# Expert remainders of up to 32 tokens taken out of the 128-token tiles and put, in plain fp32, between steps of the last stage

## The chip, the cores and the metric

The program runs on one core of one Trainium2 chip. Its engines work side by side and meet only at semaphores: TensorE (matmuls; PE in the profile, its weight loads PEld), VectorE (DVE), ScalarE (ACT), GpSimd (POOL) and SyncE (SP), which issues most of the DMAs. The metric is the device time of one execution in microseconds; lower is better.

## What is computed

Three parts follow each other: a windowed attention, a mixture of experts where each token goes to one expert, and a dense feed-forward layer. The change concerns the second and third.

```python
# x: 2304 tokens x 512, out of the attention
logits = x @ w_gate + modality_bias[modality_id]
e_idx = np.argmax(logits, axis=1)                 # one of 8 experts
for e in range(8):                                # w1[e]: 512x1024, w2[e]: 1024x512
    mask = e_idx == e
    h = np.maximum(x[mask] @ w1[e], 0.0)
    out[mask] = gate_w[mask, None] * (h @ w2[e])
# last part: 2304 tokens, 512 -> 2048 -> 512
h = out @ w_in
g = np.where(h >= 1, h, np.where(h <= -1, 0.0, (h + 1) ** 2 / 4))
return g @ w_out
```

With the inputs used here the router sends 19, 1735, 3, 0, 540, 6, 0 and 1 tokens to the eight experts.

## The kernel before, in words

All of it is one program written out by hand for each engine, with counting semaphores; nothing reorders it. **Attention** fills the first 166 us. **Routing** (DVE lines 1209 to 1282) counts the tokens of each expert, gives each token a slot in an order sorted by expert, and stores the list `token_by_slot` and the gates `gate_by_slot` in DRAM.

**The expert stage** (`tile`, one on each engine, called from a loop over the experts) works on tiles of 128 slots. An expert has `ceil(tokens / 128)` tiles, so that 19 tokens, or 1, take a whole one: 1, 14, 1, 0, 5, 1, 0, 1, together 23. For a tile, POOL gathers 128 rows of x (`who`, `xt`), PE transposes them (line 792), multiplies with w1 (`h_part`), transposes h (line 821) and multiplies with w2 (`y_part`); ACT copies y out and stores it to `y_sorted` (line 1030) as the next tile begins. Precision is kept by splitting each operand in a high and a low fp32r part, so that each product takes three matmuls (`three`, lines 809 to 811): 24 for h and 24 for y, all 128 by 128 by 512. The first tile of an expert is longer than the others: ACT and DVE split its new weights then (lines 1014, 1018, 1286, 1291). SP loads an expert's w1 when the expert before has split its own, and w2 likewise; both come as 2 MB in four DMAs into `raw1` and `raw2`.

**The last stage** takes 6 groups of 384 slots (`group`, lines 877 to 907 on PE). A group has 16 steps f. In a step PE makes one 128-column piece of h (12 matmuls of 384 columns, into `u_bank`), DVE and ACT shape it (lines 1351, 1097, 1098, 1355, 1109, 1359), and PE adds the piece of two steps earlier to the output (9 matmuls of 512 columns, into banks 4 to 6). In steps 10, 11, 12 PE transposes the y rows of the group that follows (line 875, banks 0 and 1 by turns). ACT and DVE also split w_out into `wo_h` and `wo_l` during steps 1 to 6 of the first group. The groups stand in a loop of three passes of two groups. SP loads group g+1 while group g runs (`load_group`), and POOL scatters the finished rows to the output (line 611).

At the handover between the two stages SP stores the gates (line 454), loads half of w_out (line 446), waits until the last tile but one is stored, and loads the first group (lines 449, 451); DVE scales it with the gates (line 1338), and PE transposes it.

## Time and profile before

| | us |
|---|---|
| median of 3 runs | 950.2 (949.96 to 951.97) |
| the profiled execution, own time | 950.35 |
| its span, first to last instruction | 948.7 |
| PE busy | 858.4 (90%) |
| DVE busy | 444.3 (47%) |
| ACT busy | 407.7 (43%) |
| POOL busy | 77.4 |

The times of the profile count from the start of the span, and the program's own time is 1.65 us more than the span. A matmul record is longer than its distance to the next one, since matmuls overlap in the array; the distance between starts is what counts. A plain fp32 matmul shows as two records (the 48 calls of line 633 as 96), an fp32r matmul or a transpose as one.

### The profile page before, as it was taken

Reading aid. Unit: us, or ns where it says so; the run is one execution under the profiler, and the core shown is the slowest. Engines: PE = TensorE matmul, PEld = TensorE weight load, DVE = VectorE, ACT = ScalarE, POOL = GpSimd, SP = SyncE. Lnnn points to the kernel's source line nnn. Section 1 sums busy time; section 2 is a strip of 40 time slices with the busy share of each in tenths; the row PEclk is TensorE's granted clock in tenths of the full one; section 3 lists DMA queues with packets and bytes.
Section 4 is the critical chain, followed back from the end, with each engine's and each line's share of the span. In section 5 each row is a group of like instructions: output and inputs, shape, how many; then the busy total and the mean of one; then the engine's idle time right before and its main releaser. Section 6 shows DMA issues by size and latency. Waiting matters only on the chain.

```text
span 948.7 us, 15272 instructions
## 1 busy us (share of the span) xinstructions
PE 858.4 (90%) x5150; PEld 749.7 (79%) x5151; DVE 444.3 (47%) x842; ACT 407.7 (43%) x760; POOL 77.4 (8%) x124
## 2 busy tenths in 40 slices
PE   6998997069999999989985999999999999999994
PEld 5888896046888888768854889998999999999993
DVE  3878776645222222552264454444443443453441
ACT  4767775045222222542263454434443443443441
POOL 3020000001111111101100000100101001001001
PEclk9999998569999999989997899999999999999997
DMA  8977731557211111363179100200100100101000
GB/s 164 236 140 197 192 87 51 98 203 279 75 44 42 35 44 44 123 221 121 43 204 213 50 1 1 68 1 0 66 0 21 45 0 33 33 0 64 2 0 33
DMA packets 86013, 77.70 MB, mean 82 GB/s; under 512 B 59808, under 2 KB 64416, under 8 KB 85472
## 3 DMA queue, kind: packets, MB, share of 16 engines
q1 hardware_dynamic: 74304, 54.48, 21.3%
q0 software_dynamic: 5904, 16.54, 6.0%
q10 hardware_dynamic: 5776, 6.30, 2.5%
q8 instruction: 17, 0.28, 0.1%
q14 instruction: 12, 0.10, 0.0%
HBM read 60.76 MB, written 16.54 MB: 81 GB/s over the span
## 4 chain that ended last, share of the span: by engine, by line
PE 72%; DVE 8%; ACT 6%; issue 6%; DMA 5%; ACTq 1%; DVEq 1%; POOLq 0%; another core or an unknown queue 0%; SPq 0%; POOL 0%
PE bank L809 20%; PE bank L811 20%; PE bank L810 20%; PE bank L709 3%; PE bank L821 2%; DMA y_sorted<-y_sb 2%; PE bank L737 1%; DMA token_by_slot<-sorted_tok 1%; PE bank L875 1%; DVE mx L1136 1%; ACT KT L949 1%; PE bank L699 1%; PE bank L792 1%; ACT win_h L961 1%; DVE w_l L1286 1%
## 5 line engine op out<-in xcount | busy, mean ns | idle before, releaser
L1097 ACT ACTIVATE above<-bank,minus 128x384 f32<-128x384 f32 x96 | 55.8, 582 | 169.8 <-DVE ramp L1351 169.8
L809 PE MATMUL bank<-wo_h,g_h 128*128 128x512 f32 x288 | 114.2, 396 | 0.3 <-DVE g_l L1359 0.2
L811 PE MATMUL bank<-wo_h,g_l 128*128 128x512 f32 x288 | 113.6, 395 | 0.0
L810 PE MATMUL bank<-wo_l,g_h 128*128 128x512 f32 x288 | 113.4, 394 | 0.0
L1296 DVE TENSOR_TENSOR hT_l<-bank,hT_h 128x512 fp32r<-128x512 f32 x46 | 31.7, 690 | 151.0 <-ACT hT_h L1022 151.0
L1355 DVE TENSOR_TENSOR ramp<-ramp,above 128x384 f32<-128x384 f32 x96 | 53.6, 559 | 103.7 <-ACT ramp L1098 103.7
L809 PE MATMUL bank<-w_h,xT_h 128*128 128x512 f32 x184 | 78.2, 425 | 13.2 <-DVE w_l L1286 13.2
L1351 DVE TENSOR_SCALAR ramp<-bank 128x384 f32<-128x384 f32 x96 | 53.3, 555 | 58.0 <-PE bank L811 58.0
L809 PE MATMUL bank<-w_h,hT_h 128*128 128x512 f32 x184 | 76.7, 417 | 1.7 <-DVE hT_l L1296 1.7
L1359 DVE TENSOR_TENSOR g_l<-ramp,g_h 128x384 fp32r<-128x384 f32 x96 | 53.6, 559 | 51.2 <-ACT g_h L1109 51.2
L811 PE MATMUL bank<-w_h,xT_l 128*128 128x512 f32 x184 | 74.4, 404 | 0.0
L810 PE MATMUL bank<-w_l,xT_h 128*128 128x512 f32 x184 | 74.3, 404 | 0.0
L1109 ACT ACTIVATE g_h<-ramp 128x384 fp32r<-128x384 f32 x96 | 50.4, 525 | 51.7 <-DVE ramp L1355 45.0
L811 PE MATMUL bank<-w_h,hT_l 128*128 128x512 f32 x184 | 72.2, 392 | 0.0
L810 PE MATMUL bank<-w_l,hT_h 128*128 128x512 f32 x184 | 72.0, 391 | 0.0
L809 PE MATMUL bank<-yT_a,win_h 128*128 128x384 f32 x192 | 65.9, 343 | 1.4 <-DVE yT_a L1344 1.4
L811 PE MATMUL bank<-yT_a,win_l 128*128 128x384 f32 x192 | 65.7, 342 | 0.0
L810 PE MATMUL bank<-yT_a,win_h 128*128 128x384 f32 x192 | 65.5, 341 | 0.0
L811 PE MATMUL bank<-yT_b,win_l 128*128 128x384 f32 x192 | 64.8, 338 | 0.0
L809 PE MATMUL bank<-yT_b,win_h 128*128 128x384 f32 x192 | 64.7, 337 | 0.0
L810 PE MATMUL bank<-yT_b,win_h 128*128 128x384 f32 x192 | 64.5, 336 | 0.0
L811 PEld LDWEIGHTS bank<-wo_h,g_l 128*128 128x128 f32 x288 | 54.0, 188 | 11.7
(199 smaller groups left out, 1665.6 us busy)
## 6 DMA issues: line engine op xcount, KB each, us to landing
raw<-in_moe_w SPq DMA_DIRECT2D x48, 512.0 KB, 5.9
y_sorted<-y_sb ACTq DMA_DIRECT2D x24, 256.0 KB, 2.0
yraw<-y_sorted SPq DMA_DIRECT2D x7, 768.0 KB, 4.6
qn<-in_q SPq DMA_DIRECT2D x32, 144.0 KB, 3.2
kn<-in_k SPq DMA_DIRECT2D x32, 144.0 KB, 3.6
win_raw<-in_moe_w_in SPq DMA_DIRECT2D x4, 1024.0 KB, 7.8
wout_raw<-in_moe_w_out SPq DMA_DIRECT2D x8, 512.0 KB, 11.7
vn<-in_v SPq DMA_DIRECT2D x16, 144.0 KB, 3.4
```

Source lines behind the costliest of these rows:

```text
L699: pe.matmul(dst[0:nq, 0:nt * nk].rearrange("p (t c) -> p t c", t=nt), ident16[0:nq, 0:nq], mask, start=True, stop=False)
L709: last = pe.matmul(dst[0:nq, i * nk:(i + 1) * nk], QT[u % 2][:, q0:q0 + nq], KT[u % 2][rows][:, k0:k0 + nk], start=False, stop=(i == nt - 1))
L809: pe.matmul(dst, ah, bh, start=start, stop=False)
L810: pe.matmul(dst, ah, bl, start=False, stop=False)
L811: return pe.matmul(dst, al, bh, start=False, stop=stop)
L821: last = pe.transpose(bank[3 + half_][:, j * P:(j + 1) * P], h_sb[:, c * P:(c + 1) * P], ident)
L1097: nc.scalar.activation(above[f % 2], u_bank[f % 3][:, 0:TG], ACT.Relu, bias=minus1).then_inc(r_done, 1)
L1109: nc.scalar.activation(g_h[f % 2], ramp[f % 2], ACT.Copy).then_inc(gh_done, 1)
L1296: nc.vector.tensor_tensor(hT_l[:, cs, :].rearrange("p c t -> p (c t)"), bank[3 + half_][:, :], hT_h[:, cs, :].rearrange("p c t -> p (c t)" ...
L1351: nc.vector.tensor_scalar(ramp[f % 2], u_bank[f % 3][:, 0:TG], -1.0, 1.0, ALU.max, ALU.min).then_inc(c_done, 1)
L1355: nc.vector.tensor_tensor(ramp[f % 2], ramp[f % 2], above[f % 2], ALU.add).then_inc(g_done, 1)
L1359: nc.vector.tensor_tensor(g_l[f % 2], ramp[f % 2], g_h[f % 2].bitcast(f32), ALU.subtract).then_inc(gl_done, 1)
```

## The change

An expert now has `floor((tokens + 95) / 128)` tiles, so a rest of up to 32 tokens has none. For these inputs that gives 0, 14, 0, 0, 4, 0, 0, 0: 18 tiles. The rests (19, 0, 3, 0, 28, 6, 0 and 1 tokens) are put behind all tiles in the sorted order; where they start is written to the table for each expert. The routing got more DVE operations for that.

For each of the 8 experts, with tokens left or not, a block of 32 rows is computed within the last stage in plain fp32. The output columns are cut in four, and each quarter goes to its own 32 columns of the array (`lane`). `small_hidden`: 4 by 4 matmuls with 32 weight columns and 256 moving ones. `small_transposed`: 2 transposes. `small_out`: 8 by 4 matmuls with 32 weight columns and 128 moving ones. They all use bank 0. The block of expert n comes at steps 10, 12, 14 of group n/2 for even n, and at steps 2, 4, 6 of the group after for odd n. DVE clamps h in between (`hs`), ACT copies the transposed h (`hsT`) and y (`ys`).

The weights of a block, 2 MB for w1 and 2 MB for w2, share one 16 KB region per partition, the one that `wout_raw1` used: `sw1` of block n is loaded when block n-1 has its output, `sw2` when block n has its h. The two gathers of x for the blocks follow those of the tiles. The last group is loaded after the last block is stored.

The y transposes moved to steps 12, 13, 14, all to bank 1, and fall away in the last group. The loop of the last stage is written out on every engine.

```diff
+SR = 32
+SLANES = P // SR
+SF, SD = F1 // SLANES, DM // SLANES
+Y_STEP = 12
...
+        sw1 = at(STAGE, "sw1", [P, KD, F1], f32, 16 * KB)
+        sw2 = at(STAGE, "sw2", [P, KF1, DM], f32, 16 * KB)
+        xTs = at(MASKS, "xTs", [P, 2, KD, P], f32, 0)
...
+        def small_at(g, f, phase):
+
+            n = 2 * g + (f - phase) // 8 - 1
+            return n if (f - phase) % 8 == 0 and 0 <= n < E else None
...
+            sp.wait_ge(pad_st, 80)
+            for n in range(E):
+                row = small_row(n)
+                sp.dma_start(who_s[n // SLANES][n % SLANES * SR:(n % SLANES + 1) * SR, :], tok_dram[bass.ds(row, SR), :],
+                             allow_slow_non_contiguous=True).then_inc(who_s_in, 16)
...
+            for g in range(NG - 2):
+                sp.wait_ge(yt_tr, 3 * g + 3)
+                sp.wait_ge(out_free, g + 1)
+                load_group(g + 1)
+                for n in (2 * g, 2 * g + 1):
+                    if n == 0:
+                        sp.wait_ge(wo_lo, 8)
+                    else:
+                        sp.wait_ge(sy_done, n)
+                    load_sw1(n)
+                    if n:
+                        store_small(n - 1)
+                    sp.wait_ge(sh_done, n + 1)
+                    load_sw2(n)
+            store_small(E - 1)
+            sp.wait_ge(yt_tr, 3 * (NG - 1))
+            sp.wait_ge(out_free, NG - 1)
+            sp.wait_ge(sy_st, 16 * SLANES * E)
+            load_group(NG - 1)
...
+            def small_hidden(n):
+
+                pe.wait_ge(sw1_in, 64 * (n + 1))
+                if n:
+                    pe.wait_ge(sy_ev, n)
+                s, rows = n // SLANES, slice(n % SLANES * SR, (n % SLANES + 1) * SR)
+                for c in range(KD):
+                    for lane in range(SLANES):
+                        last = pe.matmul(bank[0][lane * SR:(lane + 1) * SR, 0:SF], xTs[:, s, c, rows], sw1[:, c, lane * SF:(lane + 1) * SF],
+                                         start=(c == 0), stop=(c == KD - 1))
+                last.then_inc(sh_done, 1)
...
+            def small_out(n):
+
+                pe.wait_ge(sht_ev, n + 1)
+                pe.wait_ge(sw2_in, 64 * (n + 1))
+                for c in range(KF1):
+                    part = c // (SF // P)
+                    for lane in range(SLANES):
+                        last = pe.matmul(bank[0][lane * SR:(lane + 1) * SR, 0:SD], hsT[:, c % (SF // P), part * SR:(part + 1) * SR],
+                                         sw2[:, c, lane * SD:(lane + 1) * SD], start=(c == 0), stop=(c == KF1 - 1))
+                last.then_inc(sy_done, 1)
...
-                    if f in (10, 11, 12):
-                        y_transposed(g2 * 6 + (3 * i + 3 + f - 10), g2 * 2 + (i + 2), bank[(i + 1 + f - 10) % 2], f - 10)
+                        if small_at(g, f, 2) is not None:
+                            small_hidden(small_at(g, f, 2))
+                        if small_at(g, f, 4) is not None:
+                            small_transposed(small_at(g, f, 4))
+                        if small_at(g, f, 6) is not None:
+                            small_out(small_at(g, f, 6))
+                    if g < NG - 1 and Y_STEP <= f < Y_STEP + 3:
+                        y_transposed(3 * g + 3 + f - Y_STEP, g + 2, bank[1], f - Y_STEP)
...
-            then(nc.vector.tensor_scalar(ti[:, 0, :], tf[:, 0, :], float(P - 1), None, ALU.add))
+            then(nc.vector.tensor_scalar(ti[:, 0, :], tf[:, 0, :], float(P - 1 - SR), None, ALU.add))
...
+            then(nc.vector.scalar_tensor_tensor(placed, tf[:, 1, :], float(P), tf[:, 0, :], ALU.mult, ALU.min))
+            nc.vector.tensor_tensor(limit, start, placed, ALU.add)
+            then(nc.vector.tensor_tensor_scan(ends, ones_f[:, 0:E], placed, 0.0, ALU.mult, ALU.add))
+            nc.vector.tensor_tensor(shift, ends, limit, ALU.subtract)
+            then(nc.vector.tensor_tensor(beyond, slot, spread(limit, NR), ALU.is_ge))
+            then(nc.vector.scalar_tensor_tensor(down, ends, tf[:, 8, E - 1:E], shift, ALU.subtract, ALU.add))
+            nc.vector.tensor_tensor(slot, slot, spread(shift, NR), ALU.add)
+            then(nc.vector.tensor_tensor(beyond, beyond, spread(down, NR), ALU.mult))
+            then(nc.vector.tensor_tensor(slot, slot, beyond, ALU.subtract))
```

Two places show how the instructions stand. First PE, in step 10 of the first group before; `yT_a` and `win` are the first product's operands, `yraw` the rows of the next group, `wo` and `g` the second product's:

```order
L809 MATMUL bank<-yT_a_100,win_h 128x384
L810 MATMUL bank<-yT_a_101,win_h 128x384
L811 MATMUL bank<-yT_a_100,win_l 128x384
L871 REGISTER_ALU
L873 REGISTER_ALU
L875 MATMUL bank<-ident,yraw 128x128 x4
L895 REGISTER_ALU
L809 MATMUL bank<-wo_h_88,g_h_107 128x512
L810 MATMUL bank<-wo_l_89,g_h_107 128x512
L811 MATMUL bank<-wo_h_88,g_l_109 128x512
```

And PE in the same step of the changed kernel (`sw_139` is `sw1`):

```order
L864 MATMUL bank<-yT_a_100,win_h 128x384
L865 MATMUL bank<-yT_a_101,win_h 128x384
L866 MATMUL bank<-yT_a_100,win_l 128x384
L934 MATMUL bank<-sw_139,xTs 32x256 x16
L864 MATMUL bank<-wo_h_88,g_h_107 128x512
L865 MATMUL bank<-wo_l_89,g_h_107 128x512
L866 MATMUL bank<-wo_h_88,g_l_109 128x512
```

The y transposes left this place, and 16 small matmuls stand between the two products. Second, SP at the handover before, with the semaphores that it waits for:

```order
L454 DMA gate_by_slot<-sorted_gate 128x18x1 [waits sorted_ev]
L455 ISA
L446 DMA wout_raw_56<-in_moe_w_out 128x2x512 [waits w1_lo]
L446 DMA wout_raw_56<-in_moe_w_out 128x2x512 x3
L460 ISA
L449 DMA yraw<-y_sorted 128x3x512 [waits y_st,gate_st]
L451 DMA tok_g_129<-token_by_slot 128x3x1
L451 DMA gate_g_131<-gate_by_slot 128x3x1
L446 DMA wout_raw_57<-in_moe_w_out 128x2x512 [waits w2_lo]
L446 DMA wout_raw_57<-in_moe_w_out 128x2x512 x3
```

And SP of the changed kernel, from the first load of w_out on:

```order
L469 DMA wout_raw_56<-in_moe_w_out 128x2x512 [waits w1_lo]
L469 DMA wout_raw_56<-in_moe_w_out 128x2x512 x3
L506 ISA
L473 DMA yraw<-y_sorted 128x3x512 [waits y_st,gate_st]
L475 DMA tok_g_131<-token_by_slot 128x3x1
L475 DMA gate_g_133<-gate_by_slot 128x3x1
L469 DMA wout_raw_57<-in_moe_w_out 128x2x512 [waits w2_lo]
L469 DMA wout_raw_57<-in_moe_w_out 128x2x512 x3
L514 REGISTER_ALU
L473 DMA yraw<-y_sorted 128x3x512 [waits y_st,out_free,yt_tr]
L475 DMA tok_g_132<-token_by_slot 128x3x1
L475 DMA gate_g_134<-gate_by_slot 128x3x1
```

The order at the handover is the same; what moved is when its waits are over. The first loads of w_out wait for `w1_lo` of the last expert that has tiles, which was the expert of the last tile and is now the one of the last four.

## Rows read from the trace of the kernel before

**Rows 1.** The page's first line: the span.
```profile
span 948.7 us, 15272 instructions
```
**Rows 2.** Busy time by stretch: start:end, length, PE, PEld, DVE, ACT, POOL, granted clock, DMA share, GB/s.
```profile
509.20:523.50 14.30, 2.85 (x13) 2.42 (x12) 5.44 (x8) 4.39 (x6) 0.00 (x0) 0.59 0.92 319
523.50:937.50 414.00, 412.26 (x2088) 373.57 (x2088) 186.96 (x336) 175.62 (x324) 15.57 (x16) 0.99 0.07 22
```
**Rows 3.** Timeline of PE, first or last matmul of a tile: start us, length, instruction.
```profile
199.94 0.80 PE L809 MATMUL bank<-w_h,xT_h 128*128 128x512 f32 x1 [4.04 <-DVE w_l L1286]
...
216.50 0.39 PE L811 MATMUL bank<-w_h,hT_l 128*128 128x512 f32 x1
218.62 0.49 PE L809 MATMUL bank<-w_h,xT_h 128*128 128x512 f32 x1 [1.73 <-DVE w_l L1286]
...
232.20 0.39 PE L809 MATMUL bank<-w_h,xT_h 128*128 128x512 f32 x1
...
244.48 0.39 PE L809 MATMUL bank<-w_h,xT_h 128*128 128x512 f32 x1
...
392.24 0.50 PE L809 MATMUL bank<-w_h,xT_h 128*128 128x512 f32 x1 [0.27 <-DVE w_l L1286]
...
406.88 0.39 PE L811 MATMUL bank<-w_h,hT_l 128*128 128x512 f32 x1
410.20 0.79 PE L809 MATMUL bank<-w_h,xT_h 128*128 128x512 f32 x1 [2.93 <-DVE w_l L1286]
```
**Rows 4.** The handover on PE, by its timeline.
```profile
508.87 0.39 PE L811 MATMUL bank<-w_h,hT_l 128*128 128x512 f32 x1
519.34 2.80 PE L875 MATMUL bank<-ident,yraw 128*128 128x128 f32 x12 [10.08 <-DVE yraw L1338]
523.54 0.69 PE L809 MATMUL bank<-yT_a,win_h 128*128 128x384 f32 x1 [1.41 <-DVE yT_a L1344]
```
**Rows 5.** Timeline of SP: the store of the gates, ahead of the handover.
```profile
492.62 0.40 SPq L454 DMA_DIRECT2D gate_by_slot<-sorted_gate  x1
```
**Rows 6.** The chain that ended last, at the handover.
```profile
494.73 15.62 DMA y_sorted<-y_sb
```
**Rows 7.** DMA issues: count, KB each, median us from issue to landing.
```profile
y_sorted<-y_sb ACTq DMA_DIRECT2D x24, 256.0 KB, 2.0
...
gate_by_slot<-sorted_gate SPq DMA_DIRECT2D x1, 9.0 KB, 17.3
```
**Rows 8.** Busy time by stretch around the handover, columns as in rows 2.
```profile
511.70:523.50 11.80, 2.80 (x12) 2.42 (x12) 5.44 (x8) 3.91 (x6) 0.00 (x0) 0.50 0.92 319
523.50:528.80 5.30, 5.26 (x16) 5.26 (x17) 0.56 (x1) 0.42 (x1) 0.00 (x0) 0.50 0.31 89
```
**Rows 9.** Timeline of PE around plain fp32 matmuls in three column groups (line 633).
```profile
62.13 1.50 PE L633 MATMUL bank<-xT,wg 128*32 128x192 f32 x24
63.56 0.55 PE L722 MATMUL bank<-ident,probs 96*128 96x96 f32 x4
```
**Rows 10.** Timeline of PE around a y transpose in the last stage.
```profile
566.72 0.34 PE L811 MATMUL bank<-yT_a,win_l 128*128 128x384 f32 x1
566.89 0.60 PE L875 MATMUL bank<-ident,yraw 128*128 128x128 f32 x4
...
567.57 0.39 PE L810 MATMUL bank<-wo_l,g_h 128*128 128x512 f32 x1
```
**Rows 11.** Timeline of DVE in the routing.
```profile
172.37 0.35 DVE L1237 TENSOR_TENSOR slot<-slot,oneh 96x192 f32<-96x192 f32 x1
172.76 0.61 DVE L1238 TENSOR_REDUCE pos_f<-slot 96x24 f32<-96x192 f32 x1
```
**Rows 12.** The expert weights' loads, 512 KB each: us from issue to landing.
```profile
DMA to landing us min/median/max: 3.5/5.9/10.3
```
**Rows 13.** DMA queues from 523 to 662 us: fetches of instructions.
```profile
q8 instruction: 5, 0.08, 0.3%
```

More of the change, by code:

```diff
@@ L204, in build @@
         minus1 = at(R, "minus1", [P, 1], f32)
-        tbl = at(R, "tbl", [1, 5 * E + 3], i32)
+        tbl = at(R, "tbl", [1, 6 * E + 3], i32)
+        who_s = [at(R, f"who_s{i}", [P, 1], i32) for i in range(2)]
         tok_g = [at(R, f"tok_g{i}", [P, 3, 1], i32) for i in range(2)]
@@ L909, in _ @@
             pe.wait_ge(win_lo, 4 * KD)
+            pe.wait_ge(xs_ev, 1)
             for j in range(3):
                 y_transposed(j, 1, y_bank[j], j)
-            with pe.Fori(0, NG // 2) as g2:
-                for i in range(2):
-                    group(g2, i)
+            pe.wait_ge(xs_ev, 2)
+            for g in range(NG):
+                group(g)
         @block.scalar
@@ L1091, in _, with group @@
             act_e.sem_inc(out_ev_act, 1)
-            def group(g2, i):
-                chunk0 = act_e.snap(g2 * 32 + 16 * i)
+            def group(g):
+                chunk0 = KF2 * g
                 for f in range(KF2):
@@ L1098, in group @@
                     nc.scalar.activation(ramp[f % 2], ramp[f % 2], ACT.Square, bias=half, scale=0.5).then_inc(sq_done, 1)
-                    if f in (10, 11, 12):
-                        if f == 10:
+                    if g < NG - 1 and Y_STEP <= f < Y_STEP + 3:
+                        if f == Y_STEP and g == 0:
                             act_e.wait_ge(wo_lo, 8)
-                        y_high(g2 * 6 + (3 * i + 4 + f - 10), (yT_b, yT_a)[i], bank[(i + 1 + f - 10) % 2], f - 10)
-                    if i == 0 and 1 <= f < 7:
-                        with act_e.If(g2 < 1):
-                            wo_high(f + 1)
+                        y_high(3 * g + 4 + f - Y_STEP, (yT_b, yT_a)[g % 2], bank[1], f - Y_STEP)
+                    if g == 0 and 1 <= f < 7:
+                        wo_high(f + 1)
+                    n = small_at(g, f, 5)
+                    if n is not None:
+                        act_e.wait_ge(sht_done, n + 1)
+                        nc.scalar.activation(hsT.rearrange("p c t -> p (c t)"), bank[0][:, SF:2 * SF], ACT.Copy).then_inc(sht_ev, 1)
+                    n = small_at(g, f, 7)
+                    if n is not None:
+                        act_e.wait_ge(sy_done, n + 1)
+                        if n:
+                            act_e.wait_ge(sy_st, 16 * SLANES * n)
+                        nc.scalar.activation(ys, bank[0][:, 0:SD], ACT.Copy).then_inc(sy_ev, 1)
                     act_e.wait_ge(g_done, chunk0 + (f + 1))
@@ L1116, in group @@
                     nc.scalar.activation(o_sb[:, j, :], bank[4 + j][:, :], ACT.Copy).then_inc(out_ev_act, 1)
-            with act_e.Fori(0, NG // 2) as g2:
-                for i in range(2):
-                    group(g2, i)
+            for g in range(NG):
+                group(g)
         @block.vector
@@ L1234, in _ @@
-            nc.vector.tensor_copy(tbl[:, 4 * E + 1:4 * E + 2], tf[:, 4, E - 1:E]).then_inc(counted, 1)
+            then(nc.vector.tensor_tensor_scan(tf[:, 4, :], ones_f[:, 0:E], tf[:, 2, :], 0.0, ALU.mult, ALU.add))
+            nc.vector.tensor_tensor(tbl[:, 3 * E:4 * E], tf[0:1, 4, :], tf[0:1, 2, :], ALU.subtract)
+            nc.vector.tensor_copy(tbl[:, 4 * E + 1:4 * E + 2], tf[0:1, 4, E - 1:E]).then_inc(counted, 1)
+            start, placed, ends, limit, shift, down = ex3[:, :, 0], tf[:, 7, :], tf[:, 8, :], tf[:, 9, :], tf[:, 10, :], tf[:, 11, :]
@@ L1371, in _ @@
                 y_low(j + 1, yT_a, y_bank[j], j)
-            with dve.Fori(0, NG // 2) as g2:
-                for i in range(2):
-                    group(g2, i)
+            for g in range(NG):
+                group(g)
 _INS = ["q", "k", "v", "moe_modality_id", "moe_w_gate", "moe_modality_bias", "moe_w1", "moe_w2", "moe2_w_in", "moe2_w_out"]
```

177 lines of the change are left out of this document (105 added, 72 removed).

## The prediction

> **What bounds the kernel now.** I read the busy time by stretch first. In the last stage (523.5 to 937.5 us) PE is busy for 412.26 of 414.0 us at a granted clock of 0.99, while DVE and ACT are busy for less than half of it [rows 2]. So whatever is added to PE there is paid in full, and what is added to DVE and ACT there has room. The second view is the timeline of PE in the expert stage: ordinary tiles follow each other at 12.28 us (232.20 to 244.48), and the first tile of an expert is longer, with a wait for split weights at its start (2.93 us at 410.20) [rows 3]. The third is the handover: PE ends the last tile at 508.87 + 0.23 = 509.10, idles for 10.08 us, transposes, and begins the last stage at 523.54 [rows 4]. So a removed tile is time on the path, and so is the handover.
>
> **The routing, +2.4.** The new lines put about eight DVE operations into the serial chain ahead of the sort. Four are 96 by 192 like line 1237, which takes 172.76 - 172.37 = 0.39 us to the next one [rows 11]: 1.6 us. The other four work on 8 elements a row; I take 0.2 each, half of the wide one, 0.8 us. What follows the sort (the table's new columns) lies beside the store of the token list. If that cover were gone, it would cost another 1 us.
>
> **The expert stage, -80.3.** Before, it runs on PE from 199.94 to 509.10, 309.2 us [rows 3, 4]. After, there are 18 tiles, 14 and 4. The first takes 199.94 to 216.50 + 0.23, 16.8 us, and the second no longer waits until 218.62 for a new expert's weights [rows 3]. The other 13 of that expert are ordinary: 13 x 12.28 = 159.6. Then comes the change of expert, 0.27 of idle as at 392.24, and two empty experts to pass, for which I add 0.5 (bounds 0 and the 2.93 us at 410.20): 0.8. The first tile of the second expert is 392.24 to 406.88 + 0.23 = 14.9, and three more are 36.8. The sum is 228.9, so the stage is 80.3 us shorter. That is more than 5 x 12.28 = 61.4, since four of the five removed tiles are first tiles with their waits.
>
> **The gate store, +1.0.** Before, SP stores the gates at 492.62, after the loads of the last expert [rows 5]. That store of 4-byte elements takes 17.3 us to land, and the y store issued just behind it takes 15.62 us [rows 6] where the median is 2.0 [rows 7]. It slows everything on the DMA engines. After, SP comes to it when the second of two experts has its weights ordered, near 220 us, in the second tile. The gather of x behind it may then take some 10 us instead of 3 or so. It is issued when the tile before has transposed its x, a whole tile (12.28 us) ahead of its use, so it just fits. I take 1 us; the bounds are 0 and 15.62 - 2.0 = 13.6.
>
> **The handover, -10.4.** The chain there was: store of the last tile but one (15.62 us) [rows 6], load of group 0, scale, transposes. Two reasons for its length go. The gate store is long done, and the first half of w_out is ordered at the first of the last expert's four tiles. So the store lands while the last tile runs, and group 0 is in SBUF and scaled before that tile ends. What is late next is the plain chain from the transposes to the first matmul: 523.54 - 519.34 = 4.2 us at half clock [rows 4]. At full clock the 12 transposes take about 1.2 less. In exchange there are the four transposes of the second gather (0.45, below) and the copy of them on ACT ahead of the y copies (0.6). That is 4.0 instead of 14.4.
>
> **The clock, -1.3.** After the long idle the granted clock was 0.50 until 528.8, and 5.3 us of matmuls ran at it [rows 8], which lost 2.65 us. With less than 2 us of idle in one piece I expect to keep about half of that.
>
> **The eight blocks, +34.0.** The nearest row is line 633: plain fp32, 32 weight columns, three column groups. 24 records, eight rounds of three, take 63.56 - 62.13 = 1.43 us up to the next matmul, 0.179 us a round with entry and exit in it [rows 9]. A round of three at 192 columns one after another would be three times that, so the lanes do run together, and I take four to do the same. By columns: `small_hidden` has 4 x 2 rounds of 256 columns, 8 x 0.179 x 256/192 = 1.91 us. `small_out` has 8 x 2 rounds of 128, 16 x 0.179 x 128/192 = 1.91. Two transposes cost half of the four of line 875, which move the next product from 0.17 + 0.23 to 567.57 - 566.72 = 0.85, so 0.45 for four and 0.23 for two [rows 10]. That is 4.05; I add 0.2 for entering from and leaving to matmuls whose records are longer than those of the row. 8 x 4.25 = 34.0. The bounds: 8 x 4.05 = 32 below. Above, if a record of 128 columns still needed the 1.43/24 = 0.060 us that one of 192 does, `small_out` would take 64 x 0.060 = 3.8 us and the eight 49.
>
> The Trainium skill, TensorEngine Tiling (Array Packing), Key Properties, says that a change of the tiling mode drains TensorE. By that rule each block pays at four changes for the part of a neighbour's record that the next one usually covers: the record of line 811 is 0.34 us at a distance of 0.17 [rows 10], so 0.17 x 4 = 0.7 us instead of my 0.2. The sum would be 4 us higher; rows 9, where this entry and exit are part of the 1.43 us, speak for less.
>
> **The rest of the last stage, -0.9.** The y transposes of the last group go: three times 0.45, -1.4 [rows 10]. Block 0 can load `sw1` only when w_out is split (step 6 of group 0), and is used in step 10. Four DMAs of 512 KB land 5.9 us after their issue, 10.3 at worst [rows 12], and the four issues take some 2; there are about 8 us, so I take a wait of 0.5 (bounds 0 and 4). Behind that wait on PE stand the sum of two steps earlier and every later step, so a late load is paid in full. All later loads have four steps: a step is 12 x 0.17 + 9 x 0.23 = 4.1 us, so 16.5 us and more for 2 MB. The small evictions on ACT and DVE (`hs`, `hsT`, `ys`) hide behind PE by rows 2. The load of the last group now follows block 7 in step 6 of group 4 and is wanted in step 11, some 20 us later.
>
> **Sum.** 2.4 - 80.3 + 1.0 - 10.4 - 1.3 + 34.0 - 0.9 = -55.5. From the profiled execution's 950.35 (span 948.7 [rows 1] and 1.65 around it) that gives 894.85; the median of the runs, 950.2, is the same within 0.02%. I say 895.
>
> **Rivals.** (1) The blocks cost more: the bound of 49 us above, or a drain at every change. For it: no row has four lanes or 128 columns in them. Against: rows 9. With 6.5 us a block it is 34.0 -> 52, time 913. (2) The gate store stalls tiles, up to 13.6 us, time 907. For it: rows 6. Against: a tile of slack. (3) Instruction fetches. The loop body is fetched in its first pass, five blocks of the queue q8 up to 662 us [rows 13], and written out the code must come through all six groups beside 2 MB loads. For it: a fetch behind a full queue may be late. Against: PE is busy for 412.26 of 414.0 us although the first pass did fetch [rows 2]. Eight late fetches of 1.3 us give 905. (4) Weights late: if a 2 MB load took 3 us longer than the 16.5 us between its order and use, 16 loads would cost 48, time 943. Against: landings of 5.9. (5) Slower than before: the column groups don't run together in this place. Then `small_hidden` is 32 records of 256/192 x 0.160 = 0.213 us and `small_out` 64 of 0.107, 13.7 us, with transposes 13.9, and the eight 111 us: 950.35 - 55.5 - 34 + 111 = 972. The 0.160 is an estimate from 0.179 less the ends. It decides from a block of (55.5 + 34.0) / 8 = 11.2 us on. Against it stands the 1.43 us of rows 9.
>
> **How the numbers follow.** Forecast as worked out, 888 to 902: 0.62. Rival 1: 0.13. Rival 2: 0.08. Rival 3: 0.07. Rival 4: 0.04. Rival 5: 0.02. Other gains, below 888 (a shorter handover or fewer waits at first tiles): 0.04. The range of 8 in 10 is 887 to 914: it holds the forecast, rivals 2 and 3, and most of rival 1. About 0.2% is what a measurement of this kernel can tell from no change. Faster by more than that: 0.97; within: 0.01; slower: 0.02.
>
> **What would show it.** The expert stage on PE lasts 229 us, with starts 12.28 us apart, also at 225 to 250 us (otherwise the gate store stalls it). Between the last tile and the first product of the last stage lie 4 us. A visit of `small_hidden` or `small_out` moves the next matmul by about 2.0 us; its four lanes start within a few hundredths of a microsecond. The last stage lasts 414 + 34 - 0.9 - 1.3 = 446 us, with PE idle for less than 3 us. If visits are 4 us, or PE waits for `sw1` or `sw2` in more than block 0, the prediction is wrong.

## The result, and the profile after

| | before | after |
|---|---|---|
| median of 4 runs, us | 950.08 (948.6 to 951.97) | 898.13 (895.93 to 902.05) |
| profiled execution, own time | 950.35 | 902.05 |
| its span | 948.7 | 900.4 |

The ratio is 0.9474, with an interval of 0.9438 to 0.951. The prediction was 895, so the median is 3.1 us above it. The profiled execution of the changed kernel is the slowest of its four, and the accounts below are those of that one.

The page's first line and its busy times, against 948.7 [rows 1]:

```profile
span 900.4 us, 15448 instructions
PE 821.0 (91%) x5626; PEld 716.4 (80%) x5627; DVE 397.4 (44%) x803; ACT 365.9 (41%) x718; POOL 70.4 (8%) x115
```

Busy time by stretch of the kernel after (columns as in rows 2): the expert stage, the handover, the first 3 us of the last stage, and the last stage. They answer to [rows 2, 8].

```profile
205.00:436.00 231.00, 227.10 (x1080) 185.58 (x1080) 65.15 (x86) 64.79 (x102) 28.80 (x35) 0.98 0.26 79
436.00:442.90 6.90, 3.15 (x18) 2.70 (x17) 5.71 (x8) 5.37 (x8) 0.00 (x0) 0.72 0.22 80
442.90:445.90 3.00, 3.00 (x10) 3.00 (x11) 0.00 (x0) 0.00 (x0) 0.00 (x0) 0.50 0.24 90
442.90:889.10 446.20, 444.99 (x2860) 393.04 (x2860) 187.31 (x338) 177.46 (x336) 14.87 (x16) 1.00 0.28 96
```

PE is busy for 444.99 of 446.20 us in the last stage: 2860 records where there were 2088. The 772 more are the 96 of each of the eight blocks' products and their 2 transposes, less the 12 of the y transposes that went. DVE and ACT still stand below half.

The timeline of PE after, at the ends of the expert stage, at tile 3, at the change of expert and at the handover. It answers to [rows 3, 4].

```profile
204.94 0.79 PE L864 MATMUL bank<-w_h,xT_h 128*128 128x512 f32 x1 [7.01 <-DVE w_l L1410]
...
239.67 0.66 PE L847 MATMUL bank<-ident,xt 128*128 128x128 f32 x4 [0.37 <-DMA xt<-x_tokens,who]
...
380.83 0.39 PE L866 MATMUL bank<-w_h,hT_l 128*128 128x512 f32 x1
383.96 0.49 PE L864 MATMUL bank<-w_h,xT_h 128*128 128x512 f32 x1 [2.74 <-DVE w_l L1410]
...
435.70 0.39 PE L866 MATMUL bank<-w_h,hT_l 128*128 128x512 f32 x1
438.33 0.65 PE L923 MATMUL bank<-ident,xt 128*128 128x128 f32 x4 [2.24 <-DMA xt<-x_tokens,who_s]
438.82 2.54 PE L964 MATMUL bank<-ident,yraw 128*128 128x128 f32 x12
...
442.86 0.66 PE L864 MATMUL bank<-yT_a,win_h 128*128 128x384 f32 x1 [1.50 <-DVE yT_a L1468]
```

The stage begins at 204.94 instead of 199.94 and ends at 435.70 + 0.23 = 435.93: 231.0 us. Between the last tile and the first product of the last stage lie 6.9 us, with a wait of 2.24 in them that the prediction did not have. The change of expert leaves 383.96 - 381.06 = 2.9 us without a matmul.

The same timeline around the first blocks:

```profile
486.49 1.93 PE L934 MATMUL bank<-sw,xTs 128*32 128x256 f32 x32 [0.59 <-DMA sw<-in_moe_w]
488.36 0.50 PE L864 MATMUL bank<-wo_h,g_h 128*128 128x512 f32 x1
...
506.12 0.34 PE L866 MATMUL bank<-yT_a,win_l 128*128 128x384 f32 x1
506.38 1.95 PE L952 MATMUL bank<-sw,hsT 128*32 128x128 f32 x64
508.27 0.66 PE L964 MATMUL bank<-ident,yraw 128*128 128x128 f32 x4
...
525.46 1.94 PE L934 MATMUL bank<-sw,xTs 128*32 128x256 f32 x32
527.32 0.50 PE L864 MATMUL bank<-wo_h,g_h 128*128 128x512 f32 x1
...
888.82 0.39 PE L866 MATMUL bank<-wo_h,g_l 128*128 128x512 f32 x1
```

A visit of `small_hidden` (32 records) moves the next product by 488.36 - 486.49 = 1.87 us, one of `small_out` (64 records) by 1.89. Before the visit at 506.38 stand 0.26 us where a product of 384 columns takes 0.17, and the first product behind a visit takes some 0.10 more than its 0.23 (behind 488.36 the next one starts at 488.69, 0.34 us later). So a block costs 2.06 + 2.08, and 0.22 for its transposes: 4.4 us. Only block 0 waits for its weights, 0.59 us.

By stage, from traces (us). "Start" is from the first matmul of the sort that follows the routing (179.58 us in the kernel after) to the first product of the expert stage. The time up to the sort differs from run to run (it starts between 176.5 and 183.5 us), so kernels are compared by stage from there on. "Start" differs too where the code is the same: 25.4 in after, 26.2 to 26.8 in a_serial, a_cut and a_cut_quarter, whose first gather of x lands some 2 us later. The last stage holds the time that its first products lose to the low clock, 0 to 3 us by run.

| | start | expert stage | handover | last stage | rest | span |
|---|---|---|---|---|---|---|
| before | 22.2 | 309.2 | 14.4 | 412.4 | 12.7 | 948.7 |
| after | 25.4 | 231.0 | 6.9 | 446.2 | 11.3 | 900.4 |
| b_unrolled | 24.1 | 310.0 | 16.1 | 412.2 | 12.6 | 951.4 |
| b_gates | 23.3 | 314.0 | 3.7 | 410.6 | 12.6 | 943.4 |
| a_serial | 26.8 | 232.0 | 6.9 | 499.3 | 11.3 | 956.1 |
| a_cut | 26.2 | 231.6 | 6.3 | 421.4 | 11.3 | 879.9 |
| a_cut_quarter | 26.3 | 232.6 | 6.3 | 422.5 | 11.3 | 878.2 |
| a_two | 24.6 | 233.9 | 5.9 | 444.7 | 11.3 | 901.1 |
| a_gather | 26.3 | 230.6 | 7.0 | 446.1 | 11.3 | 904.8 |
| a_two_gather | 24.8 | 234.5 | 3.8 | 444.8 | 11.3 | 901.3 |
| a_gates | 24.6 | 231.0 | 6.5 | 446.6 | 11.3 | 898.3 |
| a_best | 24.5 | 229.8 | 7.0 | 446.8 | 11.3 | 899.1 |
| a_best_two | 22.4 | 230.6 | 3.8 | 444.7 | 11.3 | 891.0 |

### The profile page after: what moved, and what is told of

It is laid out like the page before. It is cut to its first block, busy times and chain, and to the rows that moved or that the text cites. A ratio compares the mean times of both kernels' runs of the same rounds, so it can differ in the third digit from the quotient of the medians.

```text
span 900.4 us, 15448 instructions
## 1 busy us (share of the span) xinstructions
PE 821.0 (91%) x5626; PEld 716.4 (80%) x5627; DVE 397.4 (44%) x803; ACT 365.9 (41%) x718; POOL 70.4 (8%) x115
## 4 chain that ended last, share of the span: by engine, by line
PE 72%; DMA 8%; DVE 7%; ACT 5%; issue 4%; POOL 1%; POOLq 1%; ACTq 0%; SPq 0%; DVEq 0%
PE bank L864 20%; PE bank L866 19%; PE bank L865 19%; PE bank L764 2%; DMA who<-token_by_slot 2%; PE bank L952 2%; PE bank L934 2%; DMA xt<-x_tokens,who 2%; DMA token_by_slot<-sorted_tok 1%; PE bank L876 1%; PE bank L792 1%; DMA gate_by_slot<-zero 1%; DVE mx L1247 1%; PE bank L964 1%; ACT KT L1045 1%
## 5 line engine op out<-in xcount | busy, mean ns | idle before, releaser
L1420 DVE TENSOR_TENSOR hT_l<-bank,hT_h 128x512 fp32r<-128x512 f32 x36 | 24.9, 691 | 141.8 <-ACT hT_h L1118 141.8
L864 PE MATMUL bank<-w_h,xT_h 128*128 128x512 f32 x144 | 59.7, 415 | 9.7 <-DVE w_l L1410 9.7
L864 PEld LDWEIGHTS bank<-wo_h,g_h 128*128 128x128 f32 x288 | 54.1, 188 | 14.7 <-issue 3.7
L865 PEld LDWEIGHTS bank<-wo_l,g_h 128*128 128x128 f32 x288 | 54.2, 188 | 9.2
L864 PE MATMUL bank<-w_h,hT_h 128*128 128x512 f32 x144 | 59.5, 413 | 0.6 <-DVE hT_l L1420 0.6
L1201 ACT ACTIVATE ramp<-ramp,half 128x384 f32<-128x384 f32 x96 | 58.2, 606 | 0.0
L866 PE MATMUL bank<-w_h,xT_l 128*128 128x512 f32 x144 | 58.0, 403 | 0.0
```

Of the source, the lines that this page charges most:

```text
L864: pe.matmul(dst, ah, bh, start=start, stop=False)
L865: pe.matmul(dst, ah, bl, start=False, stop=False)
L866: return pe.matmul(dst, al, bh, start=False, stop=stop)
L1201: nc.scalar.activation(ramp[f % 2], ramp[f % 2], ACT.Square, bias=half, scale=0.5).then_inc(sq_done, 1)
L1420: nc.vector.tensor_tensor(hT_l[:, cs, :].rearrange("p c t -> p (c t)"), bank[3 + half_][:, :], hT_h[:, cs, :].rearrange("p c t -> p (c t)" ...
```

## Experiments

### Do the column groups run together?

The theory: four matmuls of 32 weight columns run side by side, if they are issued one for each group by turns. In **a_serial** the same matmuls come lane by lane, so that 8 (or 16) in a row belong to one column group.

```diff
-                for c in range(KD):
-                    for lane in range(SLANES):
+                for lane in range(SLANES):
+                    for c in range(KD):
...
-                for c in range(KF1):
-                    part = c // (SF // P)
-                    for lane in range(SLANES):
+                for lane in range(SLANES):
+                    for c in range(KF1):
+                        part = c // (SF // P)
```

> The changed kernel with the two loops of each block swapped: all matmuls of one quarter of the columns, then those of the next, so that neighbours go to the same column group. Same work, same result. Theory (the blocks are cheap because the four column groups run side by side): small_hidden 32 records at about 0.216 us, small_out 64 at about 0.110, so 7 us for each visit instead of 1.87; eight blocks cost about 80 us more, time 975 to 985, slower than the kernel before. Rival (the array is never shared and the cost is set by something else, such as the issue of records): within 5 us of the changed kernel.

Measured: 959.44 us (956.07 to 962.7), ratio 1.0047 (1.0015 to 1.008): 0.5% slower than the kernel before, with the whole interval above 1. The timeline of its PE:

```profile
488.98 4.59 PE L934 MATMUL bank<-sw,xTs 128*32 128x256 f32 x32 [0.37 <-DMA sw<-in_moe_w]
493.50 0.50 PE L864 MATMUL bank<-wo_h,g_h 128*128 128x512 f32 x1
...
511.51 5.96 PE L952 MATMUL bank<-sw,hsT 128*32 128x128 f32 x64
517.39 0.44 PE L964 MATMUL bank<-ident,yraw 128*128 128x128 f32 x2
```

The visits take 4.52 and 5.88 us instead of 1.87 and 1.89, and the last stage is 53.1 us longer. So the order of the same matmuls alone decides over the whole gain. It is less than the expected 80, and the starts of the single records tell why: within a group they stand 0.216 us apart (256 columns) and 0.109 (128), but the first record of the next group starts at the time of the fifth of the eight. In `small_out` it starts with the thirteenth of the sixteen. So neighbouring groups overlap in part even in this order: 4.52 us are 21 intervals of 0.216, not 32, and 5.88 are 54 of 0.109, not 64. By turns, the four lanes start 0.007 us apart, and the next round 0.216 later.

### What does a block cost, and do its weights cost anything?

**a_cut** keeps only the first chunk of both products: 4 of 16 and 4 of 32 matmuls (so it leaves most of the remainders' sums out). **a_cut_quarter** loads a quarter of the weights as well, 8 MB instead of 32.

```diff
-                for c in range(KD):
+                for c in range(1):
...
-                for c in range(KF1):
+                for c in range(1):
```

And for a_cut_quarter also, on SP and in PE's waits:

```diff
-                for c in range(KD):
+                for c in range(1):
...
-                pe.wait_ge(sw1_in, 64 * (n + 1))
+                pe.wait_ge(sw1_in, 16 * (n + 1))
```

> The changed kernel with only the first row chunk of both products of a block (4 of 16 and 4 of 32 matmuls; the rest of a block's work, loads, evictions and waits stay; what comes out for the remainders is wrong). Theory (PE bound, blocks paid in full): 8 x (3/4 x 1.87 + 7/8 x 1.88) = 24.4 us less than the changed kernel, about 874. Rival (the blocks' cost is in their waits, mode changes or loads): less than 12 us.

> As a_cut, and each weight load of a block brings only the quarter that is used: 8 MB instead of 32 MB. Theory (the loads are hidden behind the steps and cost the neighbours nothing but a 0.6 us wait in block 0): 0 to 1.5 us less than a_cut. Rival (the loads slow the gathers, scatters or instruction fetches of the last stage): over 3 us less.

Measured: a_cut 883.35 us (878.53 to 885.1), ratio 0.9234 (0.917 to 0.9299); a_cut_quarter 881.42 us (878.29 to 883.93), ratio 0.9222 (0.9161 to 0.9283). PE of a_cut:

```profile
488.80 0.64 PE L934 MATMUL bank<-sw,xTs 128*32 128x256 f32 x8
489.37 0.50 PE L864 MATMUL bank<-wo_h,g_h 128*128 128x512 f32 x1
...
507.40 0.42 PE L952 MATMUL bank<-sw,hsT 128*32 128x128 f32 x8
```

The last stage falls from 446.2 to 421.4, by 24.8 us, 3.1 a block. By rounds it should be 6 x 0.216 + 14 x 0.109 = 2.8 a block, 22.6 in all; block 0 no longer waits, which is 0.6 more. Nearly all of the other 1.6 is the clock: the first products of the stage run at full clock in a_cut, while those of the kernel after run at half for 3.0 us and lose 1.5. A visit of two rounds takes 0.57 us, so 0.57 - 2 x 0.216 = 0.14 is its fixed part.

With three quarters of the loads gone the stage lasts 422.5 instead of 421.4. This too is the clock, by the busy time of a_cut's first 3 us and of a stretch of a_cut_quarter (columns as in rows 2):

```profile
447.20:450.20 3.00, 2.99 (x17) 3.00 (x18) 0.56 (x1) 0.04 (x1) 0.00 (x0) 1.00 0.34 95
```

```profile
445.40:449.00 3.60, 3.60 (x13) 3.60 (x12) 0.56 (x1) 0.56 (x2) 0.00 (x0) 0.53 0.47 128
```

The granted clock was 1.00 in the first and 0.53 in the second, where some 1.6 us were lost. Without them a_cut_quarter's stage would be 0.5 us shorter than a_cut's, within the 0 to 1.5 that was expected. So the 32 MB cost about 0.5 us beside the 0.59 of block 0. Rival 4 is out.

### Does writing out the loop cost or bring anything?

**b_unrolled** is the kernel before with the last stage's loop written out on each engine.

```diff
-            with pe.Fori(0, NG // 2) as g2:
+            for g2 in range(NG // 2):
```

> The kernel before with the last stage's loop written out on every engine and nothing else. Theory (written out costs and brings nothing, since PE was busy for 412.26 of 414.0 us): within 1 us of before, about 950. Rival (instruction fetches of the written-out code come late): 5 to 10 us slower.

Measured: 955.38 us (947.37 to 962.38), ratio 0.9988 (0.995 to 1.0025): no difference in the time. The last stage lasts 412.2 us instead of 412.4, but its first products run at the granted clock of 0.50 for 3.3 us where those of the kernel before do for 5.3 [rows 8], so it lost about 1.0 us less there. Written out, the stage costs some 0.8 us by this; b_gates below, whose products all run at full clock, says the same: 410.6, against 412.4 less the 2.65 lost. In the kernel after, the rows of the DMA queues from 442 to 890 us show 22 blocks of instructions where there were 5 up to 662 us [rows 13]:

```profile
q8 instruction: 22, 0.36, 0.3%
```

They come beside the loads without a wait that can be seen on PE. Rival 3, at 10 us, is out; what is left of it is below 1 us.

### The gate store

**b_gates** is b_unrolled, but the gates and the tokens of a group are read where they already stand in SBUF. The store of the gates, its wait and both loads back are gone. **a_gates** is the same in the kernel after.

```diff
-            sp.dma_start(gate_dram[0:N, :].rearrange("(c p) d -> p c d", p=P), sorted_gate, allow_slow_non_contiguous=True).then_inc(gate_st, 16)
...
-            sp.wait_ge(gate_st, 16)
...
-                for dst, src in ((tok_g, tok_dram), (gate_g, gate_dram)):
-                    sp.dma_start(dst[parity], ...).then_inc(yg_in[parity], 16)
...
-                        ... ap=tok_g[g % 2][:, j, :] ...
+                        ... ap=sorted_tok[:, 3 * g + j, :] ...
...
-                    last = nc.vector.tensor_scalar(yraw[:, j, :], yraw[:, j, :], gate_g[par][:, j, :], None, ALU.mult)
+                    last = nc.vector.tensor_scalar(yraw[:, j, :], yraw[:, j, :], sorted_gate[:, 3 * g + j, :], None, ALU.mult)
```

> The kernel before with the last stage written out, and gates and token numbers of a group taken from SBUF, where the sort left them, instead of from DRAM: the store of the gates at 492.62 and the two small loads of each group are gone. Theory (the store of 4-byte elements held up the y store and so the load of the first group): the y store lands in 2 to 4 us instead of 15.62 and the handover, 14.4 us, falls to 4 to 6. Rival (the 2 MB of w_out ordered at the same moment held it up): it stays above 10.

> The changed kernel with gates and token numbers of a group read from SBUF, where the sort left them: no store of the gates, no small loads for each group. Theory (that store held the list of the third gather back for 10.97 us and PE for 0.4 us in this kernel, 3.7 us in the one without empty experts, and has no part in the handover any more): the list lands in 2 to 4 us, no idle time of PE before the transposes of tile 3, expert stage 230.0 to 230.6 instead of 231.0, handover unchanged at 6.9, about 1 us faster in all. Rival (the store still costs the handover or the first tiles several us): over 4 us faster.

Measured: b_gates 943.03 us (two runs, 940.89 and 945.17), ratio 0.9861 (0.9831 to 0.9892). Its PE at the handover:

```profile
516.23 0.39 PE L807 MATMUL bank<-w_h,hT_l 128*128 128x512 f32 x1
516.47 1.47 PE L871 MATMUL bank<-ident,yraw 128*128 128x128 f32 x12
520.19 0.45 PE L805 MATMUL bank<-yT_a,win_h 128*128 128x384 f32 x1 [2.25 <-DVE yT_a L1340]
```

The transposes follow the last tile without a gap, and the handover takes 3.7 us instead of 14.4 or 16.1; the products behind it no longer run at the low clock. The y store that the handover waits for lands in 3.6 us, with the loads of w_out still behind it, instead of 15.62 [rows 6] (from the issues between 500 and 506 us):

```profile
y_sorted<-y_sb ACTq DMA_DIRECT2D x1, 256.0 KB, 3.6
```

The two small loads that b_gates also leaves out have little part in it: in the kernel before the last of them landed at 517.89, and the load of y, issued at 510.43 and 6.5 us under way, at 516.9. So all but about 1 us of the idle of 10.08 [rows 4] was the gate store's, and the plain chain of about 4 us that the prediction put in its place exists. The expert stage of that trace is 4.8 us longer than before (4.0 longer than in b_unrolled). It is all in the first two tiles: 3.4 us in the first, with a wait for a gather of 2.89 instead of 1.44 us and a granted clock of 0.78 instead of 0.88, and 1.5 in the second, at 0.89 instead of 1.00. What made that gather late was not followed up.

a_gates takes 898.8 us (898.13 to 899.95), ratio 0.9457 (0.9412 to 0.9502), no other than the kernel after within the intervals. In the kernel after the list of slots for tile 3 is issued at 221.82, and the gate store, at 226.31, comes while it is under way. POOL waits for it 11.28 us:

```profile
233.66 0.99 POOL L631 DMA_INDIRECT xt<-x_tokens,who  x1 [11.28 <-DMA who<-token_by_slot]
```

The timeline of POOL in a_gates has the same load, with 7.24 us until the gather can start:

```profile
219.94 0.56 POOL L639 DMA_DIRECT2D who<-token_by_slot  x1 [3.44 <-issue]
227.75 0.99 POOL L627 DMA_INDIRECT xt<-x_tokens,who  x1 [7.24 <-DMA who<-token_by_slot]
```

So the store makes the list 4.0 us late (the 7.24 without it are still more than the 2 to 4 expected). In the kernel after these fit into the tile that they have, but for the 0.37 us of wait at 239.67; the starts of that tile and the next stand 12.86 us apart instead of 12.28, so 0.6 us is the whole price. The prediction had said 1 us. The expert stage of a_gates is 231.0 us all the same, and not the 230.0 to 230.6 expected, since the first tile of each expert takes 0.3 us more in that trace.

### The empty experts and the second gather

The loop over the experts passes an expert without tiles too: its counts are read into registers, compared and jumped over, on each engine. **a_two** writes the loop out for the two experts that have tiles with these inputs (so it is right for these inputs alone). **a_gather** puts the load of the second half of w_out behind the second gather for the blocks. **a_two_gather** does both.

```diff
-            with pe.Fori(0, E) as e:
+            for e in (1, 4):
```

and for the gather, on SP behind `load_group(0)`:

```diff
+            all_gathered = sp.snap(n_tiles * 16 + 32)
...
-            sp.wait_ge(w2_lo, all_split)
+            sp.wait_ge(x_in, all_gathered)
```

> The changed kernel whose expert loop is written out for experts 1 and 4 alone, the only two that have tiles with these inputs, so that no engine passes empty experts. Theory (each empty expert costs ACT about 1.15 us of value loads and branches that nothing hides): from the sort to the first product 25.4 us falls by 1 to 3, the expert stage falls from 231.0 by 2.2 to 228.8; the handover stays within 0.4 of 6.9, since the second gather, landing 2.0 us after the last tile, is just as late there. Rival (passing is hidden behind the weights' DMA): nothing moves.

> The changed kernel with the second half of w_out ordered only after the second gather of remainder rows has landed. Theory (the gather took 6.95 us behind that 2 MB, but ACT, which passes three empty experts, is as late): the gather lands in 3 to 4 us, the handover stays within 0.4 of 6.9. Rival (the gather alone sets the handover): it falls to about 4.5.

> Both edits, of a_two and a_gather. Theory (two causes that are late at the same moment; only both together give it back): the handover falls from 6.9 to 4 to 5 us, and the rest is as in a_two. Rival (it is set by something else, such as the copies on ACT and DVE): it stays above 6.

Measured: a_two 904.54 us (902.5 to 910.22), ratio 0.9468 (0.9435 to 0.9502); a_gather 906.23 us (901.84 to 909.32), ratio 0.9473 (0.9444 to 0.9503); a_two_gather 902.69 us (902.5 to 903.11), ratio 0.944 (0.9427 to 0.9453). The kernel before was at 955.8 to 956.3 us beside these, so the ratios are what counts.

The handover is 5.9, 7.0 and 3.8 us. The 1.0 us that a_two gains, where none was expected, is the clock: its 12 y transposes take 1.47 us and not 2.54. The handover has two causes side by side, and each alone hides behind the other. The first is the passing: ACT, which has to copy what PE transposes, is busy with three empty experts (row of ACT in the kernel after, then in a_gather and, without empty experts, in a_two):

```profile
436.36 0.60 ACT L1183 ACTIVATE xTs<-bank 128x512 f32<-128x512 f32 x1 [4.42 <-issue]
```

```profile
440.79 0.60 ACT L1184 ACTIVATE xTs<-bank 128x512 f32<-128x512 f32 x1 [4.42 <-issue]
```

```profile
436.02 0.60 ACT L1183 ACTIVATE xTs<-bank 128x512 f32<-128x512 f32 x1 [0.88 <-issue]
```

That is 3.54 us for three, some 1.2 an expert. In a_gather the gather is in time, but PE itself, which passes the same experts, comes to its transposes 2.28 us late for no other reason ("issue"):

```profile
440.13 0.39 PE L867 MATMUL bank<-w_h,hT_l 128*128 128x512 f32 x1
442.80 0.65 PE L924 MATMUL bank<-ident,xt 128*128 128x128 f32 x4 [2.28 <-issue]
...
447.37 0.66 PE L865 MATMUL bank<-yT_a,win_h 128*128 128x384 f32 x1 [1.50 <-DVE yT_a L1469]
```

The second cause is that gather. In the chain of the kernel after it takes 6.95 us, behind the loads of w_out:

```profile
430.96 6.95 DMA xt<-x_tokens,who_s
```

In a_two, which passes nothing, it alone keeps PE for 1.90 us. With both removed, in a_two_gather, the transposes follow the last tile at once:

```profile
441.19 0.39 PE L867 MATMUL bank<-w_h,hT_l 128*128 128x512 f32 x1
441.42 0.60 PE L924 MATMUL bank<-ident,xt 128*128 128x128 f32 x4
...
445.21 0.41 PE L865 MATMUL bank<-yT_a,win_h 128*128 128x384 f32 x1 [1.88 <-DVE yT_a L1469]
```

a_two is not faster all the same, since its expert stage is 2.9 us longer. The timeline of its PE, and of its SP:

```profile
243.59 1.11 PE L847 MATMUL bank<-ident,xt 128*128 128x128 f32 x4 [3.70 <-DMA xt<-x_tokens,who]
```

```profile
223.16 0.37 SPq L495 DMA_DIRECT2D gate_by_slot<-sorted_gate  x1
```

The tile takes 18.8 us instead of 12.28: 3.70 of wait, and behind it 5.4 us of matmuls at a granted clock of 0.50. Two things are other than in the kernel after, in a stage that starts 0.3 us later. SP no longer passes the experts either, and issues the gate store 3 us earlier (223.16, against 226.31). And POOL issues the list of slots for this tile 3.7 us later (225.53, against 221.82), since the lists and gathers ahead of it were late already (1.74 us of wait on PE one tile in). So the list now comes behind the store and not ahead of it, and POOL waits 11.48 us for it. Which of the two shifts decides was not separated. That the store has a part is shown by a_best_two below, where it is gone and this tile has no wait. It is rival 2, small but real.

### Does it all add up?

**a_best** is a_gates with the order of a_gather, and with ACT and DVE taking the blocks' x and the y copies ahead of the first pieces of w_out. **a_best_two** is the same with the loop for the two experts.

```diff
             small_x(0)
-            for c in range(2):
-                wo_high(c)
             small_x(1)
             for j in range(3):
                 y_high(j + 1, yT_a, y_bank[j], j)
+            for c in range(2):
+                wo_high(c)
```

> a_gates, with the second half of w_out ordered behind the second gather, and ACT and DVE splitting the first parts of w_out after the y copies instead of before. Nothing in it depends on the inputs. Theory (PE, ACT and DVE pass three empty experts after the last tile, PE alone for 2.4 us): the handover falls by no more than 0.5 us, to 6.4 to 6.9. Rival (the gather, the order on ACT and the list's loads made the handover): 4 to 5 us.

> a_best with the expert loop written out for experts 1 and 4 alone. Theory (each of the three small stalls found is gone: empty experts, gather behind w_out, gate store): sort to first product 24 to 25 us, expert stage 228.5 to 229.5 (no stall in tile 3), handover 3.5 to 4, last stage 444.5 to 446; in all 8 to 9 us under the changed kernel's 900.4 us of span, ratio to before 0.935 to 0.942. Rival (one stall takes the place of another): the sum falls by less than 5 us.

Measured: a_best 899.88 us (897.74 to 900.74), ratio 0.9463 (0.9418 to 0.9509), no gain over the kernel after: its handover is still 7.0 us, as the empty experts are still passed. a_best_two 892.29 us (891.31 to 895.43), ratio 0.9394 (0.936 to 0.943), the best of all; its span is 891.0, 9.4 less than after. The first stretch is 3.0 us shorter, the handover 3.1, the last stage 1.5 (its products start at full clock), the expert stage 0.4; the rest lies ahead of the sort. Its expert stage, 230.6 us where 228.5 to 229.5 were expected, has one more late gather, in the second tile and without any gate store:

```profile
211.64 0.73 PE L844 MATMUL bank<-ident,xt 128*128 128x128 f32 x4 [2.63 <-DMA xt<-x_tokens,who]
```

For other inputs the list of experts would have to stay in registers, with a way to pass the empty ones that costs less; such a form was not tried.

## Why the prediction was right or wrong, point by point

| term | predicted | profiled run |
|---|---|---|
| routing | +2.4 | +2.2 |
| from the sort to the first product | 0 | +3.2 |
| expert stage, with the gate store | -80.3 + 1.0 | -78.2 |
| handover | -10.4 | -7.5 |
| last stage, with the clock | -1.3 + 34.0 - 0.9 | +33.8 |
| rest, and the time up to the routing | 0 | -1.8 |
| sum | -55.5 | -48.3 |

- **Routing: right.** From the first DVE operation on the logits to the one on `oneh` it is 165.74 to 172.37 before and 165.41 to 174.21 after, 6.63 and 8.80. The operations on 8 elements took 0.16 instead of 0.2.
- **The first tile: missed, 3.2 us.** The prediction put nothing there. The expert of the first tile used to be expert 0; now expert 0 is empty, and every engine must pass it before it splits weights. The time from the transposes of the first tile's x to its first product shows this apart from when the gather lands. In the rows of PE of before (its first product is at 199.94 [rows 3]), of after (204.94) and of a_two, which passes nothing, it is 6.24, 9.20 and 6.19 us; a_two_gather and a_best_two have 6.18.

```profile
193.70 1.12 PE L792 MATMUL bank<-ident,xt 128*128 128x128 f32 x4 [13.77 <-DMA xt<-x_tokens,sorted_tok]
```

```profile
195.74 1.11 PE L847 MATMUL bank<-ident,xt 128*128 128x128 f32 x4 [13.95 <-DMA xt<-x_tokens,sorted_tok]
```

```profile
199.03 1.11 PE L847 MATMUL bank<-ident,xt 128*128 128x128 f32 x4 [16.17 <-DMA xt<-x_tokens,sorted_tok]
...
205.22 0.80 PE L864 MATMUL bank<-w_h,xT_h 128*128 128x512 f32 x1 [4.00 <-DVE w_l L1410]
```

In the timeline of ACT the idle ahead of the first splits is 3.34 us in the kernel after, where the trace of before has 2.12 (first row here; the second is the change of expert):

```profile
200.83 3.90 ACT L1110 ACTIVATE w_h<-raw 128x1024 fp32r<-128x1024 f32 x4 [3.34 <-issue]
...
381.43 3.90 ACT L1110 ACTIVATE w_h<-raw 128x1024 fp32r<-128x1024 f32 x4 [4.37 <-issue]
```

- **The expert stage: right but for the change of expert.** 231.0 against 228.9 + 1.0. The step that fails is "0.27 of idle, and two empty experts, for which I add 0.5": it is 2.9 instead of 0.8. The second row above shows why: ACT needs 4.37 us to pass two experts and begin, where a_two needs 1.43. The upper bound that the prediction named for it, 2.93, is what came, and not by chance: in the kernel before, the change at 410.20 already passed an empty expert (3), and the one at 218.62, with 1.73 us of idle on PE [rows 3], passed none. Both follow an expert of one tile. ACT's rows ahead of these two have the price of one expert, 2.27 - 1.16 = 1.1 us:

```profile
214.94 3.90 ACT L1014 ACTIVATE w_h<-raw 128x1024 fp32r<-128x1024 f32 x4 [1.16 <-issue]
```

```profile
406.43 3.90 ACT L1014 ACTIVATE w_h<-raw 128x1024 fp32r<-128x1024 f32 x4 [2.27 <-issue]
```

- **The gate store: right.** 1 us was said, and 0.6 came with 0.37 of wait. That the slack of a tile covers the list's lateness is shown by a_gates; that it is thin, by a_two (3.70 us). The gate store came at 226.31, not near 220.
- **The handover: the mechanism right, the size not.** The idle went as the prediction has it: b_gates shows that the gate store made it. But the step "that is 4.0 instead of 14.4" left out two things that come late next, the second gather behind the w_out loads and the passing of three empty experts. It took 6.9. The 4.0 is real: 3.8 in a_two_gather, where both are gone.
- **The clock: right, and small.** The products after the handover run at 0.50 until 445.9, 3.0 us instead of 5.3, so 1.5 us are lost where 2.65 were: 1.2 won of the 1.3 predicted.
- **The eight blocks: a little dearer.** 4.4 us a block where 4.25 were said, 34.9 for eight. The visits were 1.87 and 1.89 for a forecast of 1.91, so reading the price per column off three groups [rows 9] holds for four. The part that was mis-sized is the 0.2 for entering and leaving, which is 0.09 + 0.10 per visit, 0.4 a block. The Trainium skill (TensorEngine Tiling (Array Packing), Key Properties) has a drain at each change of tiling mode. The trace agrees that a change is not free, but shows about 0.1 us at each, where the prediction's reading of the rule had 0.17; the 0.4 a block lies midway between its 0.2 and that reading's 0.7. And the 0.1 behind a visit is not the change's alone: behind a block's and the y transposes, which keep all 128 columns, the first product takes 0.31 us instead of 0.23 as well (497.41 to 497.72). Rival 1, at 6.5 us a block, is out.
- **The last stage as a whole.** 446 us were said and 446.2 came, partly by luck. The base was the 414.0 us of a window, while from its first product to its last the stage before lasted 412.4. What was added is 33.8, where the terms give 31.8. Of the 2.0 between them 0.9 are the blocks, 0.1 the wait of block 0 and 0.1 the clock; the written-out loop has the size of the rest, some 0.8 us by b_unrolled and b_gates. The prediction had no term for it but rival 3.
- **Rival 5** needed column groups that wait for each other. a_serial builds that case: the visits take 10.4 us together, and the kernel is slower than before. The rival's point of decision was a block of 11.2 us. From the profiled runs it is (48.3 + 33.8) / 8 = 10.3, and a_serial, whose last stage is 86.9 us longer than before, has 86.9 / 8 = 10.9 a block.

So the sum is 7.2 us short in the profiled run: 3.2 at the start, 1.1 in the expert stage (2.1 at the change of expert, less 0.4 at the gate store and 0.8 in the first tile, which took 16.0 us instead of 16.8, as the 1.44 us that PE waited in it for a gather were gone), 2.9 at the handover and 2.0 in the last stage, less 2.0 in the rows of routing and rest. The passing of empty experts, which the prediction priced at 0.5 us in one place, has a share in the first three. The median lies 3.1 us above the forecast; in which stage the other three runs of the kernel were 4 to 6 us faster than the profiled one no trace shows.

## What to carry to other kernels

When tiles are taken away, look at who still passes the empty iteration: here a loop iteration whose counts are read into registers cost ScalarE 1.1 to 1.2 us even when it did nothing, and that is paid wherever that engine is next on the path. The profile of before had that price, as idle time put down to "issue". Matmuls with 32 weight columns need a quarter of their time if the four column groups are issued by turns (0.216 us for four of 256 columns), and lose most of that if one group follows another (visits of 4.52 and 5.88 us instead of 1.87 and 1.89). Before costing a wait at its full length, ask which second wait stands right behind it: behind the gate store, which the change itself moved away, the handover had two more, and only the removal of both gave the 3.8 us. And before two traces are compared by the length of a stage, look at the granted clock at its start: in a_cut 1.5 us of it looked like work saved, and in b_unrolled it hid 0.8 us of work.

## What the runs showed of the hardware that was not expected

- Column groups issued one after another still overlap in part: the next group's first matmul starts with the fifth of eight records (a_serial), so a visit takes 4.52 us and not 32 x 0.216 = 6.9.
- Four lanes of 32 columns start 0.007 us apart, and a round costs the same 0.216 us (256 columns) or 0.109 (128) as one matmul alone.
- One store of 9 KB in 4-byte elements slows transfers of other queues: 11.28 us of wait for a list of slots instead of 7.24 in a_gates, and 15.62 us for a y store of 256 KB instead of 3.6 in b_gates, which made most of the handover's 10 us of idle.
- 22 blocks of instructions and 32 MB of weights were fetched beside a stage whose PE is busy for 444.99 of 446.20 us, with 0.59 us of wait in all for the weights.
